# A gated linear attention with two feed-forward layers: the opening reordered, with idle products between its steps, and an own order for the first tiles of the second layer

**Trace summary.** One profiled execution on the slowest core, in us unless ns is written; L12 is line 12 of the kernel. 1 busy time (PEld: TensorE's weight loads), 2 busy tenths in 40 slices (PEclk: granted clock), 3 DMA queues, 4 the chain that ended last, 5 costly groups with the idle time before them and its releaser, 6 DMA issues.

```text
span 907.4 us, 15961 instructions
## 1 busy us (share of the span) xinstructions
PE 888.6 (98%) x6140; PEld 769.0 (85%) x6140; DVE 591.3 (65%) x1047; ACT 594.9 (66%) x1029; POOL 55.4 (6%) x49
## 2 busy tenths in 40 slices
PE   6799999999999999999999999999999999999998
PEld 5688888888888888888788799999999999999997
DVE  7878634444444444332244898898898898898886
ACT  6576555554455555544566887887787877877875
POOL 1121111111111111100000000000000000000000
PEclk8999999999999999999999999999999999999999
DMA  8543421121222111100232301101101101100101
GB/s 246 192 131 100 120 78 43 43 67 54 63 65 78 43 43 43 57 13 1 90 102 90 105 1 35 36 1 35 36 1 36 35 1 36 35 1 1 35 0 35
DMA packets 25744, 50.61 MB, mean 56 GB/s; under 512 B 2754, under 2 KB 5826, under 8 KB 25666
## 3 DMA queue, kind: packets, MB, share of 16 engines
q1 hardware_dynamic: 25666, 49.56, 17.4%
HBM read 40.11 MB, written 9.44 MB: 55 GB/s over the span
## 4 chain that ended last, share of the span: by engine, by line
PE 94%; DVE 3%; issue 1%; ACT 1%; POOL 0%; DVEq 0%; ACTq 0%; POOLq 0%
PE ps L942 43%; PE ps L959 22%; PE ps L996 21%; PE ps L888 2%; PE ps L917 2%; PE ps L913 2%; PE ps L876 1%; PE ps L932 1%; DVE g_lo L747 0%; DVE work L736 0%; DVE work L743 0%; DVE work L634 0%; DVE work L733 0%; DVE w_lo L698 0%; DVE work L657 0%
## 5 line engine op out<-in xcount | busy, mean ns | idle before, releaser
L942 PE MATMUL ps<-xs,w_hi 128*128 128x512 f32 x1152 | 360.8, 394 | 4.4 <-DVE work L743 2.2
L942 PEld LDWEIGHTS ps<-xs,w_hi 128*128 128x128 f32 x1152 | 212.6, 188 | 48.3 <-issue 5.5
L942 PE MATMUL ps<-xs,w_lo 128*128 128x512 f32 x576 | 225.9, 392 | 0.0
L715 DVE TENSOR_TENSOR g_lo<-gb,g_hi 128x512 fp32r<-128x512 f32 x96 | 70.0, 729 | 218.4 <-ACT gb L485 218.4
L480 ACT ACTIVATE rb<-ps 128x512 f32<-128x512 f32 x96 | 57.3, 597 | 151.8 <-PE ps L942 151.8
L996 PE MATMUL ps<-w_hi,g_hi 128*128 128x384 f32 x384 | 129.2, 337 | 0.3 <-DVE g_lo L747 0.3
L996 PE MATMUL ps<-w_hi,g_lo 128*128 128x384 f32 x384 | 129.1, 336 | 0.0
L996 PE MATMUL ps<-w_lo,g_hi 128*128 128x384 f32 x384 | 128.9, 336 | 0.0
L942 PEld LDWEIGHTS ps<-xs,w_lo 128*128 128x128 f32 x576 | 108.2, 188 | 22.9
L959 PE MATMUL ps<-g_hi,w_lo 128*128 128x512 f32 x288 | 112.1, 389 | 0.0
L959 PE MATMUL ps<-g_hi,w_hi 128*128 128x512 f32 x288 | 112.1, 389 | 0.0
(11 more groups left out here) (67 smaller groups left out, 1093.9 us busy)
## 6 DMA issues: line engine op xcount, KB each, us to landing
work<-fkq SPq DMA_DIRECT2D x72, 224.0 KB, 3.8
stage<-w SPq DMA_DIRECT2D x24, 384.0 KB, 3.0
work<-v_tok SPq DMA_DIRECT2D x24, 256.0 KB, 3.7
x_scratch<-yo SPq DMA_DIRECT2D x6, 768.0 KB, 3.5
xs<-x_scratch SPq DMA_DIRECT2D x6, 768.0 KB, 4.5
out<-work SPq DMA_DIRECT2D x24, 192.0 KB, 2.0
yo<-w SPq DMA_DIRECT2D x8, 384.0 KB, 5.8
mx_scratch<-mx SPq DMA_DIRECT2D x1, 0.4 KB, 5.9
```

What stands on the lines that cost most here:

```text
L715: nc.vector.tensor_tensor(g_lo[:, t % 4, :], gb[:, t % 2, :], g_hi[:, t % 4, :].bitcast(F32), ALU.subtract).then_inc(s_["g1_ready"], 1)
L942: ins = nc.tensor.matmul(bank, w[:, f, k * P:(k + 1) * P], xs[:, half, part, k, :], start=k == 0 and i == 0, stop=k == KT - 1 and i == 2)
```

**Timings so far.**

| what | value |
|---|---|
| median of three executions | 908.66 us |
| the profiled execution, its own time | 909.12 us |
| its span | 907.4 us |
| TensorE busy | 888.6 us, 98% of the span |
| VectorE busy | 591.3 us, 65% |
| ScalarE busy | 594.9 us, 66% |
| TensorE busy in 60 to 200 us | all of it, granted clock 1.00 |
| TensorE busy and clock in 10 to 15, 15 to 20, 25 to 30 us | 2.71 us at 0.81, 4.63 us at 0.51, 3.58 us at 0.67 |
| TensorE busy and clock in 510 to 515, 515 to 520 us | 2.81 us at 0.98, 5.00 us at 0.67 |
| VectorE busy in 5 to 30 us | 4.71, 4.69, 4.91, 4.75 and 4.96 us of each 5 |
| first product of `up1`; the second layer's first exponential | at 31.97 us; at 499.30 us |

**Task.**

```python
# q, k, v, f_logit: (4 batches, 8 heads, 768 steps, 48)
f = 1.0 / (1.0 + np.exp(-f_logit))
state = zeros(B, H, 48, 48)
for t in range(768):
    state = f[:, :, t, :, None] * state + np.einsum('bhd,bhe->bhde', k[:, :, t], v[:, :, t])
    y[:, :, t] = np.einsum('bhd,bhde->bhe', q[:, :, t], state)
x = y.transpose(0, 2, 1, 3).reshape(3072, 384)
h = x @ w_in                 # 384 x 2048
x = np.maximum(h, 0) ** 2 @ w_out      # 2048 x 384
h = x @ w2_in
g = h * np.tanh(np.log1p(np.exp(h)))   # h itself in place of the softplus above 20
out = g @ w2_out
```

**Patch.** Opening: the PSUM banks are dealt out anew (transposed keys, results and state increments no longer share banks in the same way, the increments of jobs 2 and 3 lie in the two halves of one bank, and the first two tiles write to banks 7 and 4). Decayed keys of jobs 2 and 3 are made on GpSimd in place of VectorE. On VectorE the masks of jobs 2 and 3 come ahead of the splits of the results, and the four states come behind the splits, two of them inside tile 1. Idle products of the identity, 39 of them where 14 stood at the start, are put between the steps of TensorE. The scan of job 4 goes behind the low part of tile 0, and the windows of jobs 4 to 7 begin at tiles 3, 6, 9 and 11 in place of 2, 5, 8 and 11.

Second layer: for its first tiles the reciprocal, ratio and `g2` of tiles 0 to 2 run one step sooner, the last `x2_out` and the high part of `g2` come behind the reciprocal, and the last weight splits come four steps later.

```diff
     AHEAD = 4
-    WARM = 14
+    IDLE = [10, 6, 6, 4, 7, 1, 4, 1]
     LIMIT = 8.0e16
...
+        def k_bank(j):
+            return (4, 7, 0, 1)[j] if j < B else 4
         def y_bank(j):
-            return (4, 7, 0, 1)[j] if j < B else 4
+            return (4, 7, 2, 5)[j] if j < B else 4
...
         def ps_k(j):
-            return ps[:, y_bank(j), 0:NP * R].rearrange("p (n r) -> p n r", r=R)
+            return ps[:, k_bank(j), 0:NP * R].rearrange("p (n r) -> p n r", r=R)
...
-            return (0, 1, 2, 5)[j] if j < B else begin[j + 1] % 2
+            return (0, 1, 3, 3)[j] if j < B else begin[j + 1] % 2
         def ps_kv(j):
-            return ps[:, kv_bank(j), 0:NP * D].rearrange("p (n c) -> p n c", c=D)
+            at = 256 if j == B - 1 else 0
+            return ps[:, kv_bank(j), at:at + NP * D].rearrange("p (n c) -> p n c", c=D)
...
         def ps_h(t):
-            return ps[:, t % 2, :]
+            return ps[:, (7, 4)[t] if t < 2 else t % 2, :]
...
-        FIRST = -1
-        begin = {B - 1: FIRST}
+        begin = {}
         for j in range(B, NJ + 1):
-            begin[j] = 3 * (j - B) + 2 if j < 2 * B else NF * (j // B - 1) - 2 + 4 * (j % B)
+            begin[j] = (3, 6, 9, 11)[j - B] if j < 2 * B else NF * (j // B - 1) - 2 + 4 * (j % B)
         window = {k: j for j, k in begin.items()}
...
+        def active(t):
+            if t < 5:
+                return t - 1 if 1 <= t < 4 else None
+            return t - 2 if t - 2 < NT else None
+        def parted(t):
+            if t < 6:
+                return t - 2 if 2 <= t < 5 else None
+            return t - 3 if t - 3 < NT else None
...
             def iteration(k):
-                if (j := job(k, 0, 2)) is not None:
+                if (j := job(k, -2, 2)) is not None:
                     load_f(j)
+                if (j := job(k, -1, 2)) is not None:
                     load_k(j)
...
             load_k(4)
-            load_w(3)
             load_v(2)
             load_v(3)
+            load_w(3)
             load_q(4)
-            for k in range(FIRST, SPLIT):
+            load_f(5)
+            load_k(5)
+            load_v(4)
+            load_q(5)
+            for k in range(SPLIT):
                 iteration(k)
...
             nc.gpsimd.memset(ident[:], 0.0).then_inc(s_["zeroed"], 1)
-            nc.gpsimd.memset(st[:], 0.0).then_inc(s_["st_zeroed"], 1)
             pool.wait_ge(s_["zeroed"], 2)
...
+            nc.gpsimd.memset(st[:], 0.0).then_inc(s_["st_zeroed"], 1)
...
-            for k in range(FIRST, NT):
-                if (j := job(k, 0, 1)) is not None:
-                    decayed_keys(j)
-                    residual(j)
+            decayed_keys(2)
+            decayed_keys(3)
+            for j in range(B, NJ):
+                decayed_keys(j)
+                residual(j)
...
                     squares(k)
-                if (j := job(k, 1, 1)) is not None:
+                if (j := job(k, -2, 0)) is not None:
                     decay(j)
-                if (j := job(k, 2, 2)) is not None:
+                if (j := job(k, -4, 0)) is not None:
                     inverse_decay(j)
                 t = k - NT
-                if (u := w_tile(k)) is not None and t < 0:
+                if t < 0 and (u := w_tile(k)) is not None:
                     weights_hi(u)
...
                     out_rows((t - 5) // NF)
-                if 0 <= t - 3 < NT:
-                    g2_hi(t - 3)
-                if 0 <= t - 1 < NT:
+                if t < 6 and 0 <= t - 1:
+                    reciprocal(t - 1)
+                if t == 2:
+                    x2_out(NCH - 1)
+                if (u := parted(t)) is not None:
+                    g2_hi(u)
+                if 6 <= t and t - 1 < NT:
                     reciprocal(t - 1)
...
                     exponential(t)
-                if (u := w_tile(k)) is not None and t >= 0:
+                if t >= 4 and (u := w_tile(k - 4)) is not None:
                     weights_hi(u)
-                if t == 2:
-                    x2_out(NCH - 1)
                 for c, d in x_split(k):
...
             weights_hi(2)
-            inverse_decay(4)
             x1_hi(2)
             x1_hi(3)
-            for k in range(FIRST, SPLIT):
+            inverse_decay(4)
+            for k in range(SPLIT):
                 iteration(k)
...
             def iteration(k):
-                if (j := job(k, 0, 1)) is not None:
+                if (j := job(k, -3, 0)) is not None and j > B:
                     scan(j)
...
                     g1_lo(k)
-                if (j := job(k, 2, 1)) is not None:
+                if k == 0:
+                    scan(B)
+                if k == 1:
+                    state(2)
+                    state(3)
+                if (j := job(k, -1, 0)) is not None:
                     queries(j)
                     queries_refined(j)
-                if (u := w_tile(k)) is not None and k < NT:
+                if k < NT and (u := w_tile(k)) is not None:
                     weights_lo(u)
...
                 t = k - NT
-                if 0 <= t - 2 < NT:
-                    residual(t - 2)
-                if 0 <= t - 3 < NT:
-                    g2_lo(t - 3)
-                if 0 <= t - 2 < NT:
-                    ratio(t - 2)
-                    g2(t - 2)
-                if 0 <= t < NT:
+                if (u := active(t)) is not None:
+                    residual(u)
+                if t >= 6 and (u := parted(t)) is not None:
+                    g2_lo(u)
+                if t == 1:
                     shifted(t)
-                if (u := w_tile(k)) is not None and t >= 0:
+                if (u := active(t)) is not None:
+                    ratio(u)
+                    g2(u)
+                if t < 6 and (u := parted(t)) is not None:
+                    g2_lo(u)
+                if 0 <= t < NT and t != 1:
+                    shifted(t)
+                if t >= 4 and (u := w_tile(k - 4)) is not None:
                     weights_lo(u)
...
             scan(2)
-            first_keys(2)
             mask(0)
             scan(3)
-            first_keys(3)
+            mask(1)
             first_residual(2)
...
             queries_refined(2)
-            mask(1)
             first_residual(3)
...
             queries_refined(3)
-            state(0)
+            mask(2)
+            mask(3)
             x1_lo(0)
-            mask(2)
-            state(1)
             x1_lo(1)
-            mask(3)
             weights_lo(0)
...
             weights_lo(1)
-            state(2)
-            state(3)
             weights_lo(2)
-            for k in range(FIRST, SPLIT):
+            state(0)
+            state(1)
+            for k in range(SPLIT):
                 iteration(k)
...
                     pe.wait_ge(s_["xs_split"], j - 1 if j > B + 1 else 1)
+                if j == B:
+                    pe.wait_ge(s_["r1_ready"], 2)
                 if j == B + 1:
...
                 if j == B:
-                    pe.wait_ge(s_["s_ready"], B - 1)
+                    pe.wait_ge(s_["s_ready"], B)
                 for n in range(NP):
...
                 pe.wait_ge(s_["kT_out"], j + 1 if j < B else min(j + 2, NJ))
-                if j in (2, 3):
-                    pe.wait_ge(s_["s_ready"], j - 1)
                 if j == NJ - 1:
...
                     pe.wait_ge(s_["xs_split"], B * (c + 1))
+                if t in (2, 3):
+                    pe.wait_ge(s_["s_ready"], t - 1)
                 if (j := job(t, 2, -1)) is not None:
...
                 pe.wait_ge(s_["g1_ready"], t + 1)
-                if t == 0:
-                    pe.wait_ge(s_["s_ready"], B)
                 for d in range(KT):
...
+            def idle_products(count, bank):
+                for i in range(count):
+                    nc.tensor.matmul(ps[:, bank, 0:P], ident[:, :], ident[:, :], start=True, stop=True, skip_group_check=True)
             pe.wait_ge(s_["const_ready"], 2)
-            for i in range(WARM):
-                nc.tensor.matmul(ps[:, 0, 0:P], ident[:, :], ident[:, :], start=True, stop=True)
-
+            idle_products(IDLE[0], 1)
             keys(0)
+            idle_products(IDLE[1], 1)
             keys(1)
+            idle_products(IDLE[2], 1)
             scores(0)
+            idle_products(IDLE[3], 1)
             scores(1)
+            idle_products(IDLE[4], 1)
+            values(0)
             keys(2)
-            values(0)
+            increments(0)
+            idle_products(IDLE[5], 1)
+            values(1)
             keys(3)
-            increments(0)
+            idle_products(IDLE[6], 2)
             scores(2)
-            values(1)
             increments(1)
+            idle_products(IDLE[7], 5)
             scores(3)
...
             increments(3)
-            for k in range(FIRST, SPLIT):
+            for k in range(SPLIT):
                 iteration(k)
...
```

(4 more changed lines are left out.)

**Predicted.** TensorE was taken to be busy at full clock from the first tiles to the end, so only the opening and the turn could gain: 4.6 + 3.2 = 7.8 us, so 900.9 us, range 898.3 to 905.0 us.

**After the run.** New time over old: 0.998, so close to no change.

The changed kernel takes 906.58 us (median of 15 executions, 905.74 to 909.11) against 908.8 us for the kernel before (15 executions): a ratio of 0.998, with a 95% interval of 0.9971 to 0.9989. It is 2.2 us faster by the medians, where 7.8 us were forecast.

A forecast was written before the change was run, and what follows sets the result against it.

The forecast's parts named there:

- The new order of the second layer's first tiles: At the turn into the second layer: g2 of tile 1 ready about 2 us early, a gain of 3.2 us.
- the idle 2.2 us at the turn: TensorE's idle time before the sixth upward tile, ending with g2 of tile 1; the new order was to remove it.
- the 1.8 us of slow clock behind them: Slow TensorE products after the idle 2.2 us, 3.20 and 4.85 us long; 1.8 us in all was to be gained.
- the term of 0.8 us: At the turn: 0.8 us taken off the gain, since ScalarE makes tile 3 late, which may leave a short wait.
- The opening: Before the first tiles and behind the second: less VectorE work, 2.8 us, and no wait for job 4's keys, 1.8 us; together 4.6 us.
- 2.8 us sooner: VectorE ahead of job 3's split: two decayed keys of 0.69 us and two pairs of state updates of 0.72 us taken away.
- a few tenths: In the opening: if idle products also keep the clock up, its last values shorten by a few tenths of a us.
- The wait for job 4's keys: Behind the second tile TensorE waits 1.8 us; with job 4 one tile later this should go.
- The rival that was named: 25 added idle products hold the opening back and the turn only moves its wait: about 912 us; chance of slower 0.04.

**Why the prediction was wrong.**

**The main cause.** The kernel took 906.58 us, where 900.9 us were forecast and 905.0 us were the upper end of the range; a change within 0.3% had been given a chance of 0.07. The new order of the second layer's first tiles costs time, where it was forecast to gain 3.2 us. With that order alone in the kernel before, the kernel took 910.94 us against 908.66 us; with the changed opening alone it took 904.96 us. So the opening gains 3.7 us, and the turn, the stretch from the first product of the second layer to the downward products of its tiles 4 and 5, gives back 1.1 us by the two traces (38.05 us against 36.95 us); by the medians of the kernel with both parts and of the opening alone, 906.58 and 904.96 us, it is 1.6 us.

**The step that failed: the price of a late tile 3.** The forecast said that the new order has `g2` of tile 1 ready early, so that the idle 2.2 us at the turn and the 1.8 us of slow clock behind them go, and took 0.8 us off because ScalarE makes tile 3 late, "which may leave a short wait". The first part is right: `g2` of tile 1 ends 5.0 us sooner in the layer, and no product waits for it. But the upward products wait for `g2` of the tile four places back, one after another, and that of tile 3 ends 25.7 us into the layer instead of 23.5 us. The wait for it was 3.3 us, longer than the 2.2 us it replaced, and the whole slow stretch behind it stayed as well: 3.26 and 4.79 us for products that take 2.06 and 4.18 us at full clock. So the term of 0.8 us measured 3.3 + 1.8 = 5.1 us. Nor was it ScalarE that made tile 3 late: it stood idle for 2.87 us, until VectorE had shifted the tile.

**Why tile 3 was late, in two parts.** Before, VectorE worked on tile t-2 while ScalarE worked on tile t-1, and from tile 1 on `g2` came every 3.6 us. In the new order residual, ratio and `g2` of tiles 0 to 2 run one step sooner (the reciprocal stays in its step and only moves ahead in it). So for tiles 2 and 3 VectorE finishes tile t-1 before it shifts tile t, and ScalarE can't begin its three steps until then, so the two take turns and `g2` of tile 2 comes 5.9 us behind that of tile 1. With the shift of tile 3 put ahead of `g2` of tile 2, the reciprocal began 2.4 us sooner, the wait fell to 0.7 us, the slow clock did not come, and the kernel took 905.16 us. The second part is a step without an active tile: the residual of tile 3 began 2.6 us after its input was ready, behind a low part, a shift and a weight split. With residual, ratio and `g2` of tile 3 put into that step, its `g2` ended 2.6 us sooner and its wait fell to 0.7 us too, but the delay moved to later tiles, and the kernel took 910.02 us.

**A cost that was not seen.** With the last weight splits four steps later, the loads behind them in the queue are late too, among them that of the next chunk of tokens: 23.9 us into the layer instead of 13.6 us, also with the new order of the turn alone, and 13.6 us with the opening alone. That the weight splits do it is read from the chain of waits; no run put them back alone. In the changed kernel this is hidden, for the 3.3 us wait comes first (ScalarE idles 1.15 us for it). Where the first wait is shortened, it shows: in the chain to a wait of 1.1 us with tile 3's shift moved ahead, and to one of 3.06 us with tile 3 worked on a step sooner.

**The opening: right in the main, 4.6 us forecast, 3.7 us measured.** Less work on VectorE ahead of the last split of the results was to bring the first product 2.8 us sooner; it came 2.5 us sooner. This is not the same 2.8 us with a little lost. In the kernel before, VectorE did not set the end alone, for that last split waited 0.96 us for a copy of the results on ScalarE:
```profile
31.27 0.56 DVE L704 SCALAR_TENSOR_TENSOR xs<-ps,xs 128x384 fp32r<-128x384 f32 x1 [0.96 <-ACT xs L464]
```
In the kernel after, that split did not wait. With the idle products left out between the steps the first product came 1.5 us sooner, with TensorE at half clock from 15 to 20 us, and the kernel took 907.9 us. The forecast put the clock at "a few tenths"; the idle products between the steps were worth 1.0 us at the first product. On the other side, two idle stretches of VectorE ahead of the masks of jobs 2 and 3 (0.35 and 0.69 us) appeared, since scores stand behind idle products; without the last five of these the first product came another 0.8 us sooner. The keys of jobs 2 and 3, moved to GpSimd, were not free for VectorE either: a scan that overlaps the first took 1.56 us and an operation that overlaps the second 0.85 us, where their like took 1.36 and 0.68 us in the kernel before, 0.4 us in all. Together, 2.8 + 0.96 - 0.35 - 0.69 - 0.4 = 2.3 us, near the 2.5 us measured. The wait for job 4's keys was to go, 1.8 us; it went to 0.4 us, and between the first product and the second layer 1.2 us were gained.

**What was left of that wait** is a clash of GpSimd and VectorE. These lines are from the timeline of the kernel after:
```profile
35.56 0.93 DVE L723 TENSOR_TENSOR w_lo<-yo,w_hi 128x768 fp32r<-128x768 f32 x1
35.78 2.47 POOL L444 TENSOR_TENSOR work<-work 112x512 f32<-112x512 f32 x1 [16.91 <-DVE work L659]
...
36.41 0.68 DVE L740 TENSOR_TENSOR g_lo<-gb,g_hi 128x512 fp32r<-128x512 f32 x1
...
38.21 1.28 POOL L449 TENSOR_TENSOR work<-work 112x512 f32<-112x512 f32 x1
...
38.64 1.67 DVE L723 TENSOR_TENSOR w_lo<-stage,w_hi 128x768 fp32r<-128x768 f32 x1
```
The product of GpSimd takes 2.47 us here and 1.28 us for the next one; it ends at 38.25 us, 1.2 us behind the end of the second of VectorE's two subtractions, as if it had begun there. In the last line it is VectorE that is held: 1.67 us for a subtraction that takes 0.95 us elsewhere, ending 0.8 us after GpSimd is done. The Trainium skill, "SBUF — State Buffer", section "Who interferes with whom", says that a VectorE instruction with two SBUF inputs and a GpSimd instruction that reads SBUF exclude each other, and the second waits until the first is done. By that rule, these rows agree: 2.47 - 1.28 = 1.2 us of delay on GpSimd, 1.67 - 0.95 = 0.7 us on VectorE. At 1.28 us the keys would have been ready before TensorE asked for them; no run took the clash away, but with the opening alone changed this product happened to take 1.87 us, and TensorE's products show no wait for it.

**The rival that was named** had two parts, idle products that are slow and hold the opening back, and a turn that only moves its wait to a later tile, about 912 us together. The second part is what happened: the wait moved from `g2` of tile 1 to `g2` of tile 3. The first did not decide the outcome, but it exists: see the last section.

**What to carry to other kernels.**

When work is pulled forward in a pipeline of two engines, follow the waits of every buffer of the ring and not only the first: a tile that is early is worth nothing if the next ones come at the time of both engines in turn (5.9 us here) instead of overlapped (3.6 us). Test a change in two places by running each alone; here one gave 3.7 us and the other took back between 1.1 and 2.3 us, and none of the kernels that ran was clearly faster than the one with the opening only (904.96 us; 905.16 us with tile 3's shift moved ahead, where the turn itself is 1.35 us shorter than before but the traced opening was 1.5 us longer). And a step that is put off delays what is queued behind its buffer, which may show only once the wait ahead of it is gone.

**What the runs showed of the hardware that was not expected.**

The loss of clock behind one and the same idle stretch of 3.3 us is not fixed. The two groups of products behind it took 3.26 + 4.79 us in the changed kernel, 4.18 + 4.86 us in that without the last five idle products and 4.18 + 4.99 us in that with the turn alone, against 2.06 + 4.18 us at full clock: 1.8 to 2.9 us. The granted clock was 0.66 from 520 to 525 us in the first of these, and 0.50 from 525 to 530 us in the last. In the kernel with tile 3's shift moved ahead, which waits for 0.7 and 1.1 us, those behind the longer wait took 2.32 and 4.19 us, with a granted clock of 1.00.

Behind a wait of 1.8 us it can come either way. TensorE waits that long for the keys of job 4 in the kernel before and in the one with the turn alone, whose code up to there is the same. These are two products of tile 2 behind the wait, in the first and in the second:
```profile
39.93 0.62 PE L942 MATMUL ps<-xs,w_hi 128*128 128x512 f32 x2
```
```profile
40.07 1.06 PE L960 MATMUL ps<-xs,w_hi 128*128 128x512 f32 x2
```
The granted clock from 40 to 45 us was 1.00 in the first and 0.76 in the second, and from the first product to the second layer the second took 2.0 us longer.

The same is seen at the start. Keys of job 0 and the six idle products behind them, in the timeline of the kernel after and then of the kernel with tile 3's shift moved, whose opening is the same:
```profile
7.35 0.60 PE L908 MATMUL ps<-ident,work 112*128 112x112 f32 x4 [1.51 <-DVE work L668]
7.79 1.52 PE L1059 MATMUL ps<-ident 128*128 128x128 f32 x12
```
```profile
7.52 1.01 PE L908 MATMUL ps<-ident,work 112*128 112x112 f32 x4 [1.07 <-DVE work L668]
8.32 2.80 PE L1059 MATMUL ps<-ident 128*128 128x128 f32 x12
```
In the second the idle products took 1.8 times as long (2.80 against 1.52 us) and the keys 1.7 times, though the granted clock reads 1.00 in both from 6 to 10 us, so the keys of job 1, behind the idle products, began 1.5 us later, and so did the first product (30.93 instead of 29.46 us). Of the five traces with this opening, or with it up to 20 us, three had the shorter form and two the longer one. The Trainium skill, "TensorE: Matmul & The Clock Gate", section "What's actually happening", says that the number of slow products at a kernel's start differs from run to run of one kernel; these traces agree. Idle products put in to keep the clock up are then also a risk: when they are slow, what stands behind them is late.
